# Gate logits from the attention product, unnormalised rows stored during attention, and the two shared weights split on GpSimd in that stage

**Profiler page.** One profiled execution on the slowest core, in us unless ns is written; L12 is line 12 of the kernel. 1 busy time (PEld: TensorE's weight loads), 2 busy tenths in 40 slices (PEclk: granted clock), 3 DMA queues, 4 the chain that ended last, 5 costly groups with the idle time before them and its releaser, 6 DMA issues. The chain is left out here.

```text
span 1117.4 us, 20955 instructions
## 1 busy us (share of the span) xinstructions
PE 921.9 (83%) x6187; PEld 782.7 (70%) x6187; DVE 768.3 (69%) x3404; ACT 573.1 (51%) x1298; POOL 318.2 (28%) x308
## 2 busy tenths in 40 slices
PE   5777777777777777775945999999999999999985
PEld 3666656666666666654735889888898989888874
DVE  6999999999999999995963344352625334352523
ACT  5888888888888888882403221221212122321211
POOL 3444444444444444443422011111111111441101
PEclk9999999999999999997957999999999999999997
DMA  2101111110110111002623000000010002201000
GB/s 68 35 24 34 34 35 34 34 35 13 33 33 26 34 34 35 12 1 83 241 75 114 20 10 29 20 19 20 18 38 9 28 19 94 94 19 30 9 10 8
DMA packets 38186, 43.55 MB, mean 39 GB/s; under 512 B 24785, under 2 KB 24785, under 8 KB 38098
## 3 DMA queue, kind: packets, MB, share of 16 engines
q1 hardware_dynamic: 34738, 32.06, 9.0%
q0 software_dynamic: 3360, 10.49, 2.8%
HBM read 70.84 MB, written 9.96 MB: 72 GB/s over the span
## 5 line engine op out<-in xcount | busy, mean ns | idle before, releaser
L262 POOL TENSOR_TENSOR rests<-score,side 128x576 f32<-128x576 f32 x144 | 203.5, 1414 | 300.4 <-ACT side L292 300.4
L360 DVE MAX8 cand<-score 128x8 f32<-128x72 f32 x1152 | 228.1, 223 | 8.0 <-ACT score L284 7.9
L443 PE MATMUL bank<-v_sb,prob_t 128*128 128x129 f32 (+1 forms) x1440 | 213.0, 285 | 0.0
L434 PE MATMUL bank<-ident,prob 128*128 128x128 f32 x720 | 111.3, 286 | 119.6 <-DVE prob L404 119.6
L443 PEld LDWEIGHTS bank<-v_sb,prob_t 128*128 128x128 f32 (+1 forms) x1440 | 183.2, 190 | 17.6
L434 PEld LDWEIGHTS bank<-ident,prob 128*128 128x128 f32 x720 | 76.9, 142 | 168.1 <-DVE prob L404 167.8
L292 ACT ACTIVATE side<-score,bounds 128x576 f32<-128x576 f32 x144 | 111.7, 776 | 46.4 <-DVE bounds L399 46.4
L404 DVE SCALAR_TENSOR_TENSOR prob<-score,bounds,prob 128x576 f32<-128x576 f32 x144 | 115.4, 801 | 0.1
L425 PE MATMUL bank<-k_sb,q_sb 64*128 64x288 f32 (+1 forms) x576 | 104.6, 434 | 7.8 <-DMA k_sb<-k_t 6.2
L303 ACT ACTIVATE prob<-score,neg_max 128x576 f32<-128x576 f32 x144 | 109.5, 760 | 0.1
L376 DVE MAX8 top<-rests 128x8 f32<-128x576 f32 x144 | 107.0, 743 | 1.9 <-POOL rests L262 1.9
(11 more groups left out here) (178 smaller groups left out, 1890.5 us busy)
## 6 DMA issues: line engine op xcount, KB each, us to landing
raw<-w SPq DMA_DIRECT2D x22, 2048.0 KB
q_sb<-q_t SPq DMA_DIRECT2D x16, 320.0 KB, 3.0
k_sb<-k_t SPq DMA_DIRECT2D x16, 288.0 KB, 3.3
v_sb<-v SPq DMA_DIRECT2D x32, 128.0 KB, 2.3
x_rows<-x_n SPq DMA_DIRECT2D x16, 256.0 KB
win_sb<-w_in SPq DMA_DIRECT2D x1, 2048.0 KB, 7.9
wout_sb<-w_out SPq DMA_DIRECT2D x1, 2048.0 KB, 13.5
v_sb<-v SPq DMA_DIRECT2D x32, 16.0 KB, 2.2
```

What stands on the lines that cost most here:

```text
L262: pool.tensor_tensor(rests[:, s % 2, :], score[:, s % SB, :], side[:, s % 2, :], ALU.mult).then_inc(rested, 1)
L360: ins = dve.max(cand[:, sa % 2, 8 * n:8 * n + 8], score[:, sa % SB, n * CW:(n + 1) * CW])
L434: ins = pe.transpose(turned_ps[:, c * P:(c + 1) * P], prob[:, s % PB, c * P:(c + 1) * P], ident[:, :])
L443: ins = pe.matmul(out_ps[s % 2], prob_t[0:k, s % 2, c, :], v_sb[s // NT][0:k, c, :], start=(c == 0), stop=(c == KC - 1))
```

**Timings so far.**

| | us |
|---|---|
| median of 3 runs | 1118.82 (1118.36 to 1119.55) |
| the profiled execution's own time | 1119.09 |
| its span in the trace | 1117.4 |
| PE busy | 921.9 (83%) |
| DVE busy | 768.3 (69%) |
| ACT busy | 573.1 (51%) |
| POOL busy | 318.2 (28%) |
| attention ends, last VectorE instruction of it | about 510.3 |
| routing stage, first to last VectorE instruction | 523.35 to 587.25 |
| first product of the expert stage begins | 597.67 |

**Task.**

```python
scores = scale * np.matmul(q, k.transpose(0, 1, 3, 2))       # B, H, S = 4, 8, 576, head_dim 64
kth = np.partition(scores, -32, axis=-1)[..., -32:-31]
scores = np.where(scores >= kth, scores, -1e9)
attn = np.exp(scores - scores.max(-1))
attn = attn / (attn.sum(-1) + 1e-09)
x = np.matmul(attn, v)                                       # -> x: 2304 tokens x 512

logits = x @ w_gate + modality_bias[modality_id]             # 8 experts
e_idx = np.argmax(logits, axis=1); gate_w = softmax(logits)[e_idx]
x[mask_e] = gate_w * (np.maximum(x[mask_e] @ w1[e], 0.0) @ w2[e])

h = x @ w_in
solu = h * softmax(h)
ln = (solu - mu) / np.sqrt(var + 1e-06) * g_ln
out = ln @ w_out
```

**Modification.** w_gate is multiplied by v on TensorE once for each pair of heads (`weigh`), and the eight resulting columns of a head stand in `v_sb` beside v and the ones, so that the attention product yields 146 columns instead of 129. The rows go to DRAM from the attention stage undivided, 584 columns wide instead of 512, and are divided by their sums after the gather in the last stage (`normalise_rows`). The logits are summed over the heads by five VectorE instructions. w_in and w_out are loaded during attention into `raw`, and GpSimd splits them in 32 and 48 pieces of 128 x 256, one piece after each of tiles 36 to 67 and 90 to 137. The constants of the routing stage are made on GpSimd ahead of the first tile. The slow attention gets the same columns.

```diff
-VW = 2 * DH + 1
-OW = 2 * DH + 2
+HW = DH + 1 + E
+VW = 2 * HW
+XW = HP * VW
+WEIGH_EARLY = 3
+PIECES = 16
+PIECE = D * F // P // PIECES
+WIN_AT, WOUT_AT = 4 * NT, 10 * NT
...
+            def prepare(n):
+                k, part = divmod(n, 2) if n < 2 * PIECES else divmod(n - 2 * PIECES, 3)
+                at = slice(k * PIECE, (k + 1) * PIECE)
+                weight = g["raw"][:, at]
...
+                at_least(pool, prepared, n)
+                if n >= 2 * PIECES and part == 0:
+                    c = k * PIECE // D
+                    ins = pool.tensor_scalar(weight, weight, g["g_sb"][:, c:c + 1], None, ALU.mult)
+                elif part < (1 if n < 2 * PIECES else 2):
+                    ins = pool.tensor_copy(hi, weight)
+                else:
+                    ins = pool.tensor_tensor(lo, weight, hi.bitcast(F32), ALU.subtract)
+                ins.then_inc(prepared, 1)
             for t in range(TILES):
                 rest(t, t % WRAP)
+                for first, at, count in ((0, WIN_AT, 2 * PIECES), (2 * PIECES, WOUT_AT, 3 * PIECES)):
+                    if at <= t < at + count:
+                        pool.wait_ge(picked, t)
+                        prepare(first + t - at)
...
+            def save_weighed(i):
+                act.wait_ge(weighed, i + 1)
+                at_least(act, summed, (i - 1) * NT)
+                for h in range(2):
+                    act.activation(v_sb[i % 2][:, :, LOGIT[h]:LOGIT[h] + E],
+                                   weigh_ps.rearrange("p (c h e) -> p c h e", c=KC, h=2)[:, :, h, :], ACT.Copy).then_inc(weighed_sb, 1)
...
+            def weigh(i):
+                pe.wait_ge(vg_loaded, (i + 1) * 16)
+                for c in range(KC):
+                    ins = pe.matmul(weigh_ps[:, c * 2 * E:(c + 1) * 2 * E], vg_sb[i % 2][:, c * P:(c + 1) * P],
+                                    vg_sb[i % 2][:, QW:GW], start=True, stop=True)
+                ins.then_inc(weighed, 1)
...
+            dve.wait_ge(g["route_loaded"], 32)
+            dve.tensor_copy(mod_f[:, :], g["mod_sb"][:, :, 0]).then_inc(mod_step, 1)
...
             dve.wait_ge(const_set, g["N_CONST"])
             for t in range(-3, TILES):
... stage_b, VectorE
-            for b, c in ORDER:
-                if c == "tail":
...
-                elif c < FULL - 1:
-                    norm(dve, b, c).then_inc(normed, 1)
...
-            dve.tensor_copy(g["win_hl"][0][:, :, :], win_sb[:, :, :]).then_inc(ffn_rounded, 1)
-            for c in range(FC):
-                dve.tensor_scalar(wout_sb[:, c, :], wout_sb[:, c, :], g["g_sb"][:, c:c + 1], None,
-                                  ALU.mult).then_inc(wout_scaled, 1)
-            dve.wait_ge(wout_scaled, FC)
-            dve.tensor_copy(g["wout_hl"][0][:, :, :], wout_sb[:, :, :]).then_inc(ffn_rounded, 1)
-            dve.wait_ge(logits_turned, GROUPS)
-            chain(dve.tensor_tensor(logit[:, :, :], logit_ps, mod_b[:, :, :], ALU.add))
+            chain(dve.tensor_scalar(rsum[:, :, :, :], x_all[:, :, :, ONES], TINY, None, ALU.add))
+            chain(dve.reciprocal(rsum[:, :, :, :], rsum[:, :, :, :]))
+            for h in range(2):
+                ins = dve.tensor_tensor(head_logit[:, :, h, :],
+                                        x_all[:, :, :, LOGIT[h]:LOGIT[h] + E].rearrange("p i c e -> p (i c) e"),
+                                        rsum[:, :, :, h].rearrange("p i c -> p (i c)").unsqueeze(2).to_broadcast([P, PAIRS * KC, E]),
+                                        ALU.mult)
+            chain(ins)
+            chain(dve.tensor_tensor(pair_logit[:, :, :], head_logit[:, :, 0, :], head_logit[:, :, 1, :], ALU.add))
+            dve.tensor_reduce(part_logit[:, :, :, :].rearrange("p b c e -> p b (c e)"),
+                              pair_logit[:, :, :].rearrange("p (b hp c) e -> p b (c e) hp", b=B, hp=HP), AX.X,
+                              ALU.add).then_inc(parts_ready, 1)
... stage_c, VectorE
+            def normalise_rows(n):
+                hold(dve, (x_got[0], n * 16 + 16), (x_got[1], n * 16 + 16))
+                rows = x_in[:, :, :].rearrange("p u (i w) -> p u i w", w=VW)
+                dve.tensor_scalar(x_sum[:, :, :, :], rows[:, :, :, ONES], TINY, None, ALU.add).then_inc(x_step, 1)
+                hold(dve, (x_step, n * 2 + 1))
+                dve.reciprocal(x_sum[:, :, :, :], x_sum[:, :, :, :]).then_inc(x_step, 1)
+                hold(dve, (x_step, n * 2 + 2))
+                for h in range(2):
+                    head = rows[:, :, :, HEADS + h * DH:HEADS + (h + 1) * DH]
+                    dve.tensor_tensor(head, head, x_sum[:, :, :, h:h + 1].to_broadcast([P, 2, HP, DH]),
+                                      ALU.mult).then_inc(x_ready, 1)
...
                 result(1)
+                if not last:
+                    normalise_rows(m + 2)
...
+            normalise_rows(0)
             dve.wait_ge(first_rounded, 1)
             first_low(0, first_split)
             dve.wait_ge(w1_rounded, 1)
             first_low(1, w1_split)
             x_parts(lambda u: turn_about[u], X0)
             for f in range(FC):
                 h_part(lambda f: turn_about[(H0 + f) % RING], f, H0)
+            normalise_rows(1)
             dve.wait_ge(first_rounded, 2)
... stage_c, TensorE
             def turn_x(n, bank_of, use):
+                hold(pe, (x_ready, n * 2 + 2))
                 for u in range(2):
-                    pe.wait_ge(x_got[u], n * 16 + 16)
```

More of the change, by code:

```diff
@@ L39 @@
 HALF = S // 2
-VW = 2 * DH + 1
-OW = 2 * DH + 2
+HW = DH + 1 + E
+VW = 2 * HW
+HEADS = E + 1
+LOGIT = 1, VW - 1 - E
+ONES = slice(0, VW, VW - 1)
+XW = HP * VW
+GW = QW + 2 * E
 SB = 6
@@ L87, in hold, with build_program @@
         eng.wait_ge(sem, n)
-def build_program(nc, q_t, k_t, v, modality, w_gate, bias, w1, w2, w_in, w_out, g_ln, out):
+def build_program(nc, q_t, k_t, v, v_g, modality, bias, w1, w2, w_in, w_out, g_ln, out):
     with ExitStack() as ctx:
@@ L120, in build_program @@
             mod_sb = sb(ab, "mod_sb", [P, TOK_T, 2], I32)
-            wg_sb = sb(ab, "wg_sb", [P, DC, E])
-            wg_heads = sb(ab, "wg_heads", [DH, H, E])
+            mod_b = sb(ab, "mod_b", [P, TOK_T, E])
+            ones = sb(ab, "ones", [P, P])
+            before = sb(ab, "before", [P, P])
+            fold = sb(ab, "fold", [P, 3 * TAIL])
+            token_less = sb(ab, "token_less", [P, TOK_T])
+            e_minus = sb(ab, "e_minus", [P, E])
+            tile_at = sb(ab, "tile_at", [P, TOK_T])
+            slot_no = sb(ab, "slot_no", [P, SLOT_P])
+            row_no = sb(ab, "row_no", [P, P])
+            run_on = sb(ab, "run_on", [P, E, TOK_T])
             bias_sb = sb(ab, "bias_sb", [P, 2, E])
             g_sb = sb(ab, "g_sb", [P, FC])
-            x_all = sb(ab, "x_all", [P, PAIRS, KC, OW])
+            x_all = sb(ab, "x_all", [P, PAIRS, KC, VW])
             bounds = sb(ab, "bounds", [P, 2, TILES])
@@ L190, in attend_quick @@
         v_sb = [sb(f"v_sb{p}", [P, KC, VW]) for p in range(2)]
+        vg_sb = [sb(f"vg_sb{p}", [P, GW]) for p in range(2)]
         score = sb("score", [P, SB, S])
@@ L253, in _ @@
                 load_v(i, i % 2)
+                if i == 0:
+                    for_routing()
                 if i == 1:
                     for_later()
+                if i == WIN_AT // NT - 1:
+                    sp.dma_start(raw_of(DC), g["w_in"].rearrange("(c p) f -> p c f", p=P)).then_inc(win_loaded, 16)
+                if i == WOUT_AT // NT - 1:
+                    sp.wait_ge(prepared, 2 * PIECES)
+                    sp.dma_start(raw_of(FC), g["w_out"].rearrange("(c p) n -> p c n", p=P)).then_inc(wout_loaded, 16)
+                if i >= 2:
+                    sp.wait_ge(out_saved, (i - 1) * NT)
+                    rows_to_dram(sp, x_all, g["x_rows"], i - 2, g["rows_out"])
+            for i in range(PAIRS - 2, PAIRS):
+                sp.wait_ge(out_saved, (i + 1) * NT)
+                rows_to_dram(sp, x_all, g["x_rows"], i, g["rows_out"])
         @block.gpsimd
@@ L275, in _ @@
             pool.wait_ge(const_set, g["N_CONST"])
+            pool.memset(zeros[:, :], 0.0).then_inc(zero_set, 1)
+            route_constants(pool, *[g[n] for n in ("ident", "fold", "ones", "before", "token_less", "e_minus", "tile_at",
+                                                   "slot_no", "row_no", "run_on")], route_const_set, ids_set)
+            def prepare(n):
+                k, part = divmod(n, 2) if n < 2 * PIECES else divmod(n - 2 * PIECES, 3)
+                at = slice(k * PIECE, (k + 1) * PIECE)
+                weight = g["raw"][:, at]
+                hi, lo = [w[:, :, :].rearrange("p c f -> p (c f)")[:, at] for w in g["win_hl" if n < 2 * PIECES else "wout_hl"]]
+                if n == 0:
+                    pool.wait_ge(win_loaded, 16)
+                if n == 2 * PIECES:
+                    pool.wait_ge(wout_loaded, 16)
+                    pool.wait_ge(g["ffn_loaded"], 16)
+                at_least(pool, prepared, n)
```

(122 more changed lines are left out.)

197 lines of the change are left out of this document (78 added, 119 removed).

**Effect.** Faster: a run takes 2.5% less time than it did.

| | before | after |
|---|---|---|
| median, us | 1118.59 (1118.21 to 1119.55, 4 runs) | 1091.04 (1090.14 to 1092.83, 4 runs) |
| ratio | | 0.9754, 95% interval 0.9738 to 0.9771 |
| span of the profiled execution, us | 1117.4 | 1088.4 |

The table follows single events through both traces. A difference that grows from one line to the next is time lost between them, one that falls is time gained.

A forecast was written before the change was run, and what follows sets the result against it. It held that TensorE's products fill the kernel except the routing stage, where nothing overlaps with them, so its length counts in full. Sum: 1118.8 - 35.5 + 7 + 1 + 3 = 1094.3 us; predicted 1094, range 1086 to 1104.

The forecast's parts named there:

- 35.5 us off the routing stage: Routing stage: its length counts in full; 31 us less ahead of the logits and 4.5 at the held instruction.
- 31 for the logits: Routing stage: 37.98 us from first VectorE instruction to logits become about 7 us, so 31 us less.
- an instruction that seemed held by GpSimd: Routing stage, behind the logits: 4.86 us for 128x144, seemingly held while GpSimd splits w_out; 4.5 us less.
- the four wide instructions: Routing stage: two products and a sum of 128x640 and a reduction, about 1 us each, 4 in all.
- 80 pieces of the weights cost attention nothing: Attention: a 256-column piece, about 0.6 us, ends before VectorE's two-input instruction, so the tile's period should hold.
- The way to slower that it named: Attention: each GpSimd piece stops VectorE's two-input instructions, 80 times 0.6 us, about 1142 us in all; slower had chance 0.03.
- charged attention 3 us: Attention: about 2 us of waits for DMAs at the start and 1 us for the copies of `weigh`.
- charged the start of the expert stage 7 us: Expert stage start: 4.5 us for low parts now behind the gather, 2 for the division, 0.5 for wider rows.
- The step that failed: Expert stage start: low parts took 4.49 us under the gather and now stand behind it, costing 4.5 us.
- charged the later tiles 1 us for the division: Later expert tiles: the division falls where TensorE is in a product of several microseconds; 1 us for all.

**Why the prediction was right in its sum, and where its terms were off.**

The main cause of the 27.55 us: before, the routing stage had two paths of nearly equal length in front of the expert choice, and the change removed both. One was TensorE's, turning the divided rows and multiplying them by w_gate until 561.3; the other VectorE's, dividing the rows and then rounding and scaling w_in and w_out until 557.8, with GpSimd's remainder of w_out behind it until 566.7. Taking either away alone gives little. With the split alone moved into attention the kernel took 1115.05 us, 4.0 less than the 1119.07 of before in those runs; with the logits alone taken from attention and the split still in the routing stage it took 1122.56 us, 3.5 more. Together they gave 27.55. From the stage's first VectorE instruction to the ranking's instruction `mod_c` it was 43.45 us before, 39.51 with the split alone moved, 40.51 with the logits alone moved, and 7.92 with both. Part of the second path was no work: one of VectorE's eight scalings of w_out took 9.07 us where the others took 0.48, held by GpSimd's remainder of w_in.

- The prediction took 35.5 us off the routing stage: 31 for the logits that come about 7 us behind the stage's first instruction instead of 38, and 4.5 for an instruction that seemed held by GpSimd. The trace has 7.14 us for the first, and 35.53 us less in all; the four wide instructions in it took 3.6 us (0.78, 0.78, 0.82 and 1.24) where it had 4. The second was inferred from one long row (4.86 us for 128x144), and it was right: with GpSimd's work on the weights alone moved away the same instruction took 0.31 us, and with that work put back it took 8.39 us and ended within 0.2 us of GpSimd's end.
- It held that 80 pieces of the weights cost attention nothing, because each, at about 0.6 us, fits between VectorE's `pick`, a small instruction that picks a row's threshold, and its masking of the probabilities. Right: the pieces took 0.40, 0.73 or 0.92 us by their kind, and with them alone added the block behind attention began 0.09 us later. The way to slower that it named, that each piece stops VectorE's two-input instructions for its length, was priced at 80 times 0.6 us; its mechanism is real, and it is the place of the piece that avoids it. With the pieces released about a microsecond later in the tile the kernel took 1116.42 us, as attention grew by 26.7 us. The Trainium skill, GPSIMD Engine Reference, Specifications, says that GpSimd shares its SBUF interfaces with VectorE and contends with its instructions that have two SBUF inputs or run in a 2-port performance mode. For two inputs these runs agree (a masking of 0.80 us took 1.01 beside a piece); no run here shows the mode of an instruction.
- It charged attention 3 us, 2 at the start for DMAs and 1 for the copies of the new columns. The sum was about right, 3.8 by the first instruction of the routing stage, but partly by luck, as it is made of other parts. The start cost 2.76 us at the first MAX8, of which 1.30 were left at the last masking; the copies cost nothing in the period of a tile. It missed the end of attention: the last tiles' copies came another 0.4 us later, and SyncE issued the last pair's three row DMAs only then and the next block waited for that, 2.0 us more.
- It charged the start of the expert stage 7 us: 4.5 for low parts of the first weights, which VectorE now computes behind the gather of the rows and not under it, 2 for the division, 0.5 for wider rows. This is the mis-sized term: 4.42 us. With the division moved behind the low parts the first product came 1.13 us earlier behind the end of the routing stage, so the order was worth 1.13 us and not 4.5. The step that failed counted the 4.49 us of low parts in full behind the gather and as free under it, and both were wrong. Behind the division they run beside TensorE's turning of the rows and ScalarE's copies, and from the end of the division to the first product it was 5.67 us with them in between and 3.51 without, 2.16 more. Under the gather they hold it up: VectorE reads two SBUF tensors in them, beside them GpSimd's second indirect DMA took 2.26 to 2.34 us instead of 0.95, and the rows landed 1.02 us later. The division and the wider rows cost the other 3.29 us: 1.93 for VectorE's instructions of the division, about 0.4 as the rows landed later, and about 1.0 as TensorE no longer turns the first half of the rows while the second half is under way.
- It charged the later tiles 1 us for the division. They took 1.65 us less: 519.73 us from the first product to the end before, 518.08 after. TensorE shows no new wait for the division. Kernels with the changed rows took 517.6 to 518.4 us for this stretch, those with the old rows 519.7 and 520.7. The difference builds up in small steps, mostly of 0.2 us, from 0.4 us at 40 us behind the first product to 2.2 at 435, and between these the granted clock was 1.00, its level of 2.4 GHz, in both kernels; so there the clock isn't the reason. What makes it stays open, and no run was made for it.

In the two traces the terms give +3.82 - 35.53 - 0.06 + 4.42 - 1.65 = -29.0 us (attention and the check, the stretch to `mod_c`, from there to `slot_f`, the start of the expert stage, the later tiles), against -24.5 in the prediction. So 2.6 us of the miss come from the start of the expert stage and 2.6 from the later tiles, less 0.8 for attention.

**What to carry to other kernels.**

Where two engines work in parallel ahead of one join, price each path to the join and not each piece of work: taking one away gains only the difference to the other, and a change worth 27 us can be two halves that look worthless when each is tried alone. Idle time of GpSimd beside a busy VectorE can be used, but it is the place within VectorE's sequence that decides: release the work by the instruction of VectorE behind which, for long enough, only such instructions follow as the trace shows unheld beside GpSimd (here MAX8 and MATCH_REPLACE8). One input is no safe sign: a scaling with one SBUF tensor was held 8.6 us. So read the single durations of a group, as a mean hides the one that was held. Work that seems hidden under a gather may be slowing the gather.

**What the runs showed of the hardware.**

In these traces GpSimd's tensor instructions and VectorE's instructions with two SBUF inputs exclude each other, and whichever starts second is held until the other is done. In the kernel before, two instructions of VectorE ran beside GpSimd's remainder of w_out at their usual 0.3 us (one reads PSUM and one SBUF tensor, the other is a reduction of one tensor), and the next, with two SBUF inputs, took 4.86 us. The size of the held instruction doesn't matter: a `pick` of 128x9 went from 0.22 to 0.55 us behind a `rests` of 1.40 us. Where both engines have a row of such instructions, they take turns: while GpSimd divided its share of the rows in the kernel before, eight of VectorE's products of 128x256 took 0.84 us each instead of 0.41. VectorE's scaling of w_out, 128x512 with one SBUF tensor, was held in the same way, 9.07 us instead of 0.48 beside a GpSimd remainder of 9.01 us. The preparation of an indirect DMA on GpSimd is slowed by it as well, 2.3 us instead of 0.95. It works both ways: GpSimd's own copy of 128x1 (two of them, 0.30 us) took 2.41 us beside VectorE's low parts, as this row of the changed kernel's timeline shows.

```profile
566.81 2.41 POOL L1224 COPY ids_in<-slot_token 128x1 int32<-128x1 int32 x2 [7.10 <-PE bank L1513]
```
